# Attention output computed with tokens on partitions and turned by TensorE afterwards

### Which function is being tuned?

```python
# attention: batch 4, heads 8, sequence 768, head size 48
for t in range(S):
    S_re, S_im = a_t * (S_re + i S_im) + k_t v_t^T        # written out in real parts
    y[:, :, t] = einsum('bhd,bhde->bhe', q[:, :, t], S_re)
x = y.transpose(0, 2, 1, 3).reshape(B * S, H * D)         # 3072 tokens, 384 wide
for e in range(4):                                        # F = 1024
    out += p[:, e:e + 1] * (relu(x @ w1[e]) @ w2[e])
h = out @ w_in; g = maximum(0.01 * h, h); return g @ w_out   # 2048 wide
```

### What was edited?

The attention output is computed the other way round. Before, pieces of the padded state `spad` and of padded values `vpad` were stationary, 128 columns each, and `Q` and `A` moved, so that `y` came out with features on partitions, in three tiles of 128. Now `Q` and `A` are stationary, the state (96 columns) and the values as they were loaded (48 columns) move, and `y` comes out with tokens on partitions. ScalarE copies it to SBUF in slot 13 (`c`), TensorE turns it in slot 14 behind `u` (`x`, three transposes into the same PSUM bank), and the high and low parts are taken in slot 14 in place of slot 13. On VectorE the low part now stands behind the next chunk's `q0` and `k0`. The copy into `vpad`, its memset and the padding are gone.

```diff
-VPITCH = 160
-SPITCH = 192
+SPITCH = 2 * D
 PE_AT = {0: ["s0", "s1"], 3: ["s2"], 4: ["s3"], 6: ["s4"], 7: ["s5"], 9: ["s6"], 10: ["s7"],
-         12: ["t"], 13: ["y"], 14: ["u"]}
+         12: ["t"], 13: ["y"], 14: ["u", "x"]}
...
-          8: ["x7", "k5"], 10: ["k6"], 12: ["t"], 13: ["y", "+x1"], 14: ["+v", "+k0"], 15: ["s", "+x2"]}
+          8: ["x7", "k5"], 10: ["k6"], 12: ["t"], 13: ["c", "+x1"], 14: ["y", "+k0"], 15: ["s", "+x2"]}
...
-          12: ["+w"], 13: ["y"], 14: ["+q0", "+k0"], 15: ["s"]}
+          12: ["+w"], 14: ["+q0", "+k0", "y"], 15: ["s"]}
...
-        vpad = sb("vpad", [P, H * VPITCH])
+        y_tok = sb("y_tok", [P, DM])
...
-                elif what == "v":
-                    act.wait_ge(v_ld[c % 2], (b * (CB // 2) + c // 2 + 1) * 16)
-                    act.wait_ge(y_done, floor(n))
-                    act.activation(vpad[:].rearrange("p (h w) -> p h w", w=VPITCH)[:, :, 0:D],
-                                   vd[:, c % 2].rearrange("p (h w) -> p h w", w=D), ACT.Copy).then_inc(v_pad, 1)
+                elif what == "c":
+                    act.wait_ge(y_done, n + 1)
+                    act.activation(y_tok[:], yps[:, 0:DM], ACT.Copy).then_inc(y_cpd, 1)
...
                 elif what == "y":
-                    act.wait_ge(y_done, n + 1)
+                    act.wait_ge(y_turned, n + 1)
...
-            dve.memset(vpad[:], 0.0).then_inc(zeroed_v, 1)
...
             def output(n, b, c):
 
                 pe.wait_ge(masked, n * 8 + 8)
-                pe.wait_ge(v_pad, n + 1)
+                pe.wait_ge(v_ld[c % 2], (b * (CB // 2) + c // 2 + 1) * 16)
                 pe.wait_ge(q_rdy, n * 8 + 8)
                 pe.wait_ge(s_pad, floor(n * 2))
                 pe.wait_ge(y_evd, floor(n))
+                for a in range(NP):
+                    cols = slice(a * SPITCH, (a + 1) * SPITCH)
+                    if c:
+                        for pl in range(2):
+                            pe.matmul(yps[:, cols], Q[:, c % 2, pl, a * C:(a + 1) * C], spad[:, pl, cols],
+                                      start=(pl == 0), stop=False)
+                    for h in (2 * a, 2 * a + 1):
+                        mm = pe.matmul(yps[:, h * D:(h + 1) * D], A[:, h], vd[:, c % 2, h * D:(h + 1) * D],
+                                       start=(c == 0), stop=(c == 0 or h % 2 == 1))
+                mm.then_inc(y_done, 1)
+
+            def turn_y(n):
+
+                pe.wait_ge(y_cpd, n + 1)
                 for k in range(KT_):
-                    terms = []
-                    if c:
-                        for a in range(NP):
-                            off = 2 * D * a - P * k
-                            if -2 * D < off < P:
-                                at = SPITCH * a - off
-                                for pl in range(2):
-                                    terms.append((spad[:, pl, at:at + P], Q[:, c % 2, pl, a * C:(a + 1) * C]))
-                    for h in range(H):
-                        off = D * h - P * k
-                        if -D < off < P:
-                            at = VPITCH * h - off
-                            terms.append((vpad[:, at:at + P], A[:, h]))
-                    for i, (lhsT, rhs) in enumerate(terms):
-                        mm = pe.matmul(yps[:, k * C:(k + 1) * C], lhsT, rhs, start=(i == 0),
-                                       stop=(i == len(terms) - 1))
-                mm.then_inc(y_done, 1)
+                    mm = pe.transpose(yps[:, k * C:(k + 1) * C], y_tok[:, k * P:(k + 1) * P], ident[:])
+                mm.then_inc(y_turned, 1)
```

More of the change, by code:

```diff
@@ L139, in program @@
         qk_prod = sem("qk_prod")
-        v_pad = sem("v_pad")
         q_rdy = sem("q_rdy")
@@ L153, in program @@
         y_done = sem("y_done")
+        y_cpd = sem("y_cpd")
+        y_turned = sem("y_turned")
         y_hi = sem("y_hi")
@@ L522, in _ @@
                 norm(0, 0, step)
-            for what in ("x1", "k0", "v", "x2"):
+            for what in ("x1", "k0", "x2"):
                 attend(0, 0, what)
@@ L537, in _ @@
             dve.memset(heads[:], 0.0).then_inc(zeroed_v, 1)
-            dve.wait_ge(zeroed_v, 5)
+            dve.wait_ge(zeroed_v, 4)
             for hf in range(2):
                 dve.memset(heads[64 * hf:64 * hf + 64, hf:hf + 1], 1.0).then_inc(zeroed_v, 1)
-            dve.wait_ge(zeroed_v, 7)
+            dve.wait_ge(zeroed_v, 6)
             dve.memset(tiny[:], TINY).then_inc(zeroed_v, 1)
             dve.memset(turn[0][:, :, 1 + WIDTH:2 + WIDTH], 1.0).then_inc(zeroed_v, 1)
-            dve.wait_ge(zeroed_v, 9)
+            dve.wait_ge(zeroed_v, 8)
             dve.memset(p_sum[:], 0.0).then_inc(zeroed, 1)
@@ L894, in attend @@
                     output(n, b, c)
+                elif what == "x":
+                    turn_y(n)
                 else:
```

### What did one profiled run look like?

One profiled execution on the slowest core, in us unless ns is written; L12 is line 12 of the kernel. 1 busy time (PEld: TensorE's weight loads), 2 busy tenths in 40 slices (PEclk: granted clock), 3 DMA queues, 4 the chain that ended last, 5 costly groups with the idle time before them and its releaser, 6 DMA issues.

```text
span 1919.3 us, 31256 instructions
## 1 busy us (share of the span) xinstructions
PE 1745.4 (91%) x11304; PEld 1728.5 (90%) x11304; DVE 1365.9 (71%) x2516; ACT 824.8 (43%) x1618; POOL 266.3 (14%) x287
## 2 busy tenths in 40 slices
PE   0545689899999999999999999999999999999999
PEld 0545689899999999999999999999999999999998
DVE  7988996787776877877776866877866967842221
ACT  1454445354444444454354454454444444442222
POOL 3443332230110110110110110110110110100000
PEclk9776799999999999999999999999999999999999
DMA  3676598786665675666665675665665675556866
GB/s 66 189 242 183 182 335 274 274 297 205 195 200 185 182 215 173 183 209 189 187 205 171 185 216 183 182 202 187 192 202 171 196 214 180 167 182 205 270 215 220
DMA packets 154648, 389.04 MB, mean 203 GB/s; under 512 B 17024, under 2 KB 47744, under 8 KB 152192
## 3 DMA queue, kind: packets, MB, share of 16 engines
q1 hardware_dynamic: 154496, 387.04, 64.5%
HBM read 344.51 MB, written 42.47 MB: 202 GB/s over the span
## 4 chain that ended last, share of the span: by engine, by line
PE 68%; DVE 5%; issue 3%; ACT 2%; DMA 1%; DVEq 0%; SPq 0%; ACTq 0%
PE ops L922 26%; PE hps L908 25%; PE sc L831 10%; PE yps L870 4%; PE sc L883 1%; DVE n_mw L586 1%; ACT qx L428 1%; PE sc L820 1%; DVE hid L799 1%; PE sc L845 1%; DMA wb<-split 1%; PE ops L933 0%; DVE turn L589 0%; ACT act_t L510 0%; ACT K L441 0%
## 5 line engine op out<-in xcount | busy, mean ns | idle before, releaser
L922 PE MATMUL ops<-wb,hid 128*128 128x384 f32 x3456 | 677.6, 342 | 36.7 <-DVE acc L754 14.1
L922 PEld LDWEIGHTS ops<-wb,hid 128*128 128x128 f32 x3456 | 598.3, 190 | 44.7 <-issue 40.4
L908 PE MATMUL hps<-xt,wa 128*128 128x384 f32 x2304 | 443.5, 336 | 6.2 <-DMA wa<-split 4.3
L831 PE MATMUL sc<-qx,K 128*128 128x128 f32 x2688 | 354.0, 289 | 70.1 <-ACT qx L428 33.2
L908 PEld LDWEIGHTS hps<-xt,wa 128*128 128x128 f32 x2304 | 405.5, 189 | 7.2 <-DMA wa<-split 5.1
L831 PEld LDWEIGHTS sc<-qx,K 128*128 128x128 f32 x2688 | 344.2, 204 | 73.7 <-ACT qx L428 42.8
L799 DVE TENSOR_TENSOR hid<-act_t,hid 128x384 fp32r<-128x384 f32 x384 | 213.8, 557 | 251.3 <-ACT act_t L510 182.3
L510 ACT ACTIVATE hid<-hps 128x384 fp32r<-128x384 f32 x256 | 125.3, 490 | 506.6 <-PE hps L908 506.4
L428 ACT ACTIVATE qx<-Q 64x512 f32<-64x512 f32 x336 | 213.4, 635 | 48.0 <-DVE Q L627 41.4
L908 PE MATMUL hps<-x2t,wa 128*128 128x384 f32 x1152 | 219.2, 337 | 3.0 <-DMA wa<-split 1.6
L669 DVE COPY_PREDICATED A<-masks,sc 128x512 f32<-128x512 int32 x168 | 149.5, 890 | 79.7 <-PE sc L831 79.6
(11 more groups left out here) (80 smaller groups left out, 1498.9 us busy)
## 6 DMA issues: line engine op xcount, KB each, us to landing
wa<-split SPq DMA_DIRECT2D x384, 384.0 KB, 4.1
wb<-split SPq DMA_DIRECT2D x384, 384.0 KB, 3.4
split<-w_split SPq DMA_DIRECT2D x48, 768.0 KB, 5.5
ins<-heads_in SPq DMA_DIRECT2D x48, 384.0 KB, 7.2
w_raw<-w SPq DMA_DIRECT2D x64, 192.0 KB, 4.5
vd<-values SPq DMA_DIRECT2D x24, 192.0 KB, 3.7
out<-acc SPq DMA_DIRECT2D x8, 576.0 KB, 4.6
w_raw<-w_in SPq DMA_DIRECT2D x16, 192.0 KB, 5.9
```

What stands on the lines that cost most here:

```text
L831: mm = pe.matmul(sc[:, s % 2, cols], K[:, s % 2, pl, cols], qx[:, s % 2, pl, a].rearrange("p h t -> p (h t)"), start=(pl == 0), stop=(pl = ...
L908: mm = pe.matmul(hps[:, j % 2, 0:TB], w[:, a, k], x[:, c, k], start=(k + a + c == 0), stop=(k == KT_ - 1 and a == 1))
L922: mm = pe.matmul(ops[:, t, 0:DM], hid[:, j % RH, a, t * C:(t + 1) * C], wb[:, j % RB, c], start=first and a + c == 0, stop=last and a == 1)
```

### What were the times without the change?

| | |
|---|---|
| time, median of 3 runs | 1922.01 us (1920.27 to 1923.48) |
| the profiled execution | 1920.99 us, span 1919.3 us |
| TensorE matmuls (PE) busy | 1745.4 us, 91% |
| TensorE weight loads (PEld) busy | 1728.5 us, 90% |
| VectorE (DVE) busy | 1365.9 us, 71% |
| ScalarE (ACT) busy | 824.8 us, 43% |
| granted TensorE clock, mean | 0.97 |

### What was predicted before the run?

The prediction took TensorE to bound the kernel from 300 to 1740 us. Savings of 18 x 1.0 + 3 x 0.1, about 18.3 us, with other effects counted as nothing, gave 1903.5 us, range 1897 to 1911.

### Faster or slower?

About level: a run takes 0.44% more time than it did.

The changed kernel takes 1931.41 us (median of 9 runs, 1927.98 to 1933.34) where the kernel before takes 1922.22 us (9 runs on the same chips, 1918.60 to 1927.85). The ratio is 1.0044, with a 95% interval of 1.003 to 1.0057: slower, outside the predicted range of 1897 to 1911 us. The profiled execution of the changed kernel took 1932.32 us, span 1930.6 us.

A forecast was written before the change was run, and what follows sets the result against it.

The forecast's parts named there:

- What is taken out of it comes back from the end: Attention output, whole on the chain of waits (4.91 us for 44 instructions): time removed there shortens the kernel equally.
- idle time before the attention's matmuls: TensorE, 300 to 1740 us: none shown before these matmul groups, read with 90% or more busy as bound by TensorE.
- The cost of the work: Output with a state term: 32 instructions, 3.52 us, plus three transposes, 0.39 us; 3.91 against 4.91 us, 1.0 us less.
- narrower matmuls are no faster: TensorE matmuls below 128 columns: instructions count, not widths; about 0.110 us each at 96 columns.
- The 0.119 us that the prediction read for two columns: Time of one 2-column matmul on TensorE, from 0.95 us for 8, cited to show that columns hardly matter.
- the 18.3 forecast: Gain in us over 21 chunks beside dense work: 18 with a state term at 1.0, 3 without at 0.1.
- The way to the other side that the prediction named: Later low part and state hold up `s0` 1.2 us in 21 chunks: 25.2 against 18.3 us, 1929 us; slower 0.04.
- the longer way to `xt`: Copy, transposes, high part (0.49 us), low part (0.56 us); a 1.5 us delay fits the slack before `s0`, counted as nothing.

### Why was the prediction wrong?

The output stands in steps 13, 29 and 45 of a block's 48 dense steps. At steps 13 and 29 TensorE's next matmuls of the second layer need a combine: VectorE's weighted sum of one expert's output, which frees the PSUM tiles of the next expert.

The main cause: at these steps the shorter output gave its time to a wait of TensorE for the combine, and with the narrow matmuls ahead of that wait (96 and 48 columns where they had 128) the clock fell to 1.2 GHz behind five of nine such waits. The changed kernel took 1931.41 us against 1922.22 us; with the matmuls of the output widened back to 128 columns, and nearly the same waits (1.34 us in place of 1.40 to 1.44), it took 1921.60 us, the time of the kernel before (1921.59 us, measured along with it). So the low clock accounts for the loss, and without it the change is worth nothing: of the 21 outputs beside dense work only the seven at step 45, where no combine follows, kept their gain (7 x 1.08 = 7.6 us); at the other 14 the wait took it, and the transposes came on top (14 x 0.33 = 4.6 us); the 3 us left went mainly in the phase of attention alone and the first block, which the widened kernel leaves 2.4 us later than the kernel before in the profiled executions.

- **"What is taken out of it comes back from the end" was the step that failed.** The prediction saw the output whole on the chain of waits, the work that ended last, and took the chain to stay there. But the chain had a second strand of the same length: VectorE's start of the next chunk, a low part and the first tile of the combine were done within 0.1 us of the output's end. With six of the output's 22 matmuls left out of the kernel before at the 11 of those steps that have a state term, about 14.7 us of work, it took 1924.42 us against 1922.54 us with all of them: nothing came back. Step 29 took 8.29 us with all matmuls, and 8.29 us with six or eight fewer.
- **The idle time was read at the wrong group.** The prediction looked for idle time before the attention's matmuls and found none. The wait stands before the next group on the same engine, the second dense layer: 36.7 us on the page before, most of it ended by VectorE's `acc`. Part of it was the trial run of this change: at chunks without a state term the output is less than half as long, and there TensorE already waited 2.67 us for the combine, as this line of the kernel before shows (start, us, what, the wait before it):

```profile
948.67 2.97 PE L922 MATMUL ops<-wb,hid 128*128 128x384 f32 x9 [2.67 <-DVE acc L750]
```

- **The cost of the work was right.** An output with a state term fell from 4.91 to 3.50 us, and the transposes took 0.33 us (forecast 0.39): 1.08 us saved where 1.0 was forecast. That narrower matmuls are no faster held: 0.112 us an instruction at 128 columns (4.91 for 44), 0.109 at 96 and 48 (3.50 for 32). The 0.119 us that the prediction read for two columns is from a row that runs to the end of the last instruction; their starts stand 0.112 us apart too. (The sum itself gives 1903.7 us, not 1903.5.) The Trainium skill says in "TensorE: Matmul & The Clock Gate", section "LDWEIGHTS (loading the stationary operand)", that a weight load takes its time by the columns of weights, which are 128 in all these; worked out from its formula, an estimate of 107 ns. The spacing of the instructions here, 109 to 112 ns, is near it; the record of a single load in the output of the kernel before is longer, 192 ns at the median.
- **The gain was there, behind the wait.** With the next chunk's start moved behind the combine on VectorE the changed kernel took 1887.72 us and the kernel before 1898.72 us: 11.0 us of the 18.3 forecast. At step 29 that pair shows 6.70 against 8.04 us, with the transposes, 0.33 us, in the step behind.
- **The low clock was in no term of the sum.** Behind five of nine waits of 1.40 to 1.44 us in the changed kernel the next nine matmuls had the low clock, one time in part, and took 3.15 us in place of 1.81 at one such step. Time at 1.2 GHz from 460 to 1760 us: 30.7 us, and 10.2 us with the wide matmuls, all of that behind three waits of 3.1 us at chunks without a state term. Half of the difference of 20.5 us, 10.2 us, is about what the widening gave (1931.41 - 1921.60 = 9.8), and it lies where the waits are: over the six blocks behind the first the changed kernel took 1309.7 us, with wide matmuls 1299.4 and the kernel before 1300.8. A wait by itself was not enough: behind nine waits of about 1.34 us in the widened kernel and nine of 1.79 us in the kernel before with eight of the output's matmuls left out, all of which followed matmuls of 128 columns, the clock stayed at 2.4 GHz.
- **The way to the other side that the prediction named did not happen.** It was that the later low part and state would hold up `s0`, the next chunk's first scores. `s0` had no idle time before it from 300 to 1740 us, and the addition to the state ended 2.9 us ahead of it. That the longer way to `xt` delays VectorE is refuted too: 12 useless matmul instructions behind the output at steps 13 and 29 made the changed kernel 13 us faster (1918.57 us), with that longer way in place.

What stays open: the changed kernel starts its second block some 2 us late, and with the start moved behind the combine 6 us later than its counterpart; the first block and the phase of attention alone were not taken apart, and single executions of one kernel differ by several microseconds as well. Why the clock fell behind five of the nine waits and not behind the other four is not shown either.

### What carries over to other kernels?

Before work is taken out of the busiest engine, look at the first wait behind it in the engine's order, not at the wait before it: if another engine becomes ready only as that work ends (here within 0.1 us of it), the work is a cover, and nothing comes back until the other strand is shortened. Here one change in VectorE's order, the combine ahead of the next chunk's start, was worth 24 us by itself and 35 us with the change. Places in the same trace where the work happens to be shorter already, such as the first chunk of a batch element, show what the change will meet.

### What did the runs show of the hardware?

- Matmuls of 48 and 96 columns cost nearly the same as those of 128 (0.109 and 0.112 us an instruction), yet the clock behind them was not the same: widening them, with the count unchanged and nearly the same waits (1.34 us in place of 1.40 to 1.44), took away 20 of 30.7 us at 1.2 GHz and 9.8 us of the kernel's time.
- A wait of 1.44 us cost 1.34 us more behind it, where the granted clock was 0.51 (3.15 us in place of 1.81 for nine matmuls). The Trainium skill tells in "TensorE: Matmul & The Clock Gate", section "HAM oscillation — how this bites in real kernels", of idle gaps as what lowers the clock. Here nine gaps of 1.79 us behind matmuls of 128 columns did not lower it, and five of nine gaps of 1.40 to 1.44 us behind matmuls of 96 and 48 columns did.
- Useless matmuls in place of a wait made the kernel faster: with 12 instructions at each of 14 steps 1918.57 us against 1931.41 us.
